# Halves of the array for the fifth product, and TensorE's steps in twos

## The chip, the cores and the metric

The kernel runs on one core of a Trainium2 chip. The metric is the device time of one execution in microseconds (us). Three runs of the kernel before took 2420.84 to 2422.33 us, median 2421.93 us.

## The reference

A causal convolution along the sequence with 7 taps, then two feed-forward layers without a residual. x is (4, 4096, 192): 16384 tokens of 192 channels. All is float32.

```
w = softmax(weight, axis=-1)                     # (8 heads, 7 taps); a head is 24 channels
x = conv(x, w)                                   # seven shifted copies of x, weighted by head
h = x @ moe_w_in;   g = h - tanh(h);        x = g @ moe_w_out     # 192 -> 2048 -> 192
h = x @ moe2_w_in;  r = max(h, 0); g = r*r; y = g @ moe2_w_out    # 192 -> 2048 -> 192
```

## The kernel before

The tokens are worked off in 32 tiles of 512. The hidden 2048 channels of a layer are 16 blocks of 128, and a step is two blocks (PER_STEP = 2), so that a layer has 8 steps. A round is one tile's layer 1 and, shifted by a tile, another's layer 2: 16 steps, k = 0 to 15. Rounds 2 to 30 are a hardware loop.

TensorE gets near float32 precision out of the type float32r by splitting each factor into a high part (hi, the value rounded to float32r) and a low part (lo, what is missing). A product of two numbers is then hi\*hi + hi\*lo + lo\*hi. A block of `h` needs the sum over 192 input channels. The first 128 channels take three matmuls: weight hi by activation hi, weight lo by activation hi, weight hi by activation lo (lines 275 to 277). The other 64 channels have their activation's hi part in rows 0 to 63 of the tile `a_rest` and the lo part in rows 64 to 127, and the weights' tile holds the 64 rows twice. So one matmul of 128 rows gives weight hi by both parts (line 284), and one more gives weight lo by both parts (line 285, the fifth product, called L285 below). Each of the five is 128 output rows by 512 tokens, and all of a block add up in one bank of PSUM. `ph` has two slots (step number modulo 2) of two banks each; `py` has the other four banks.

Per step, TensorE runs `into_hidden` (ten matmuls into `ph`), then the product out of the hidden channels of the step two before (`out_of_hidden_1`, ten matmuls of 512 columns, lines 314 to 318; or `out_of_hidden_2`, 16 of 384 and 192 columns, lines 335 and 337). `into_hidden` of step n waits until `g` of step n - 2 is there (`g_ready`), because that read the same slot of `ph`.

ScalarE takes `ph` through tanh or relu into `act` (line 424), VectorE makes `g` from `ph` and `act` (lines 575 and 577), ScalarE rounds `g` to `g_hi` (lines 418 and 437), VectorE takes the difference as `g_lo` (line 584). All these are 128x1024. `g_hi` and `g_lo` have two slots, and `round_g` waits until TensorE has used a slot (`g_used`).

Every engine works in the order that its own program gives, with other work between the steps at fixed places k: the seven taps of the next tile (VectorE, line 621, two instructions each at k = 6, 7, 8, 10, 11, 12), the rounding and splitting of the next layer's input (`round_in`, `round_mid` on ScalarE; `low_main`, line 590, and `low_rest`, line 597, on VectorE), the copy of layer 1's output (`copy_mid`, ScalarE, k = 9), and the copy and sum of the final output (`copy_res`, k = 1; `sum_res`, line 637). GpSimd splits the weights at the start only. SyncE issues the loads and stores. `copy` on ScalarE is line 418 for all its uses.

Of the kernel before, what the change touches and what calls it, by code (L numbers as in the profile page):

```python
# [51 lines left out]
DMA = 16  # L52
SQUARE = 32


def conv_ffn_ffn(nc, x, weight, w_in_1, w_out_1, w_in_2, w_out_2, out):
# [24 lines left out]
    q_cols, q_blocks = hidden // quarters, blocks // quarters  # L81
    q_steps = steps // quarters

    with ExitStack() as ctx:
# [42 lines left out]

# [50 lines left out]
        def _(sp):  # L178
# [22 lines left out]
            def store_y(t):  # L201
                sp.wait_ge(res_ready, 2 * (t + 1))
                rows = out[bass.ds(t * TILE, TILE), :].rearrange("(c p) d -> p c d", p=P)
                sp.dma_start(rows, y_out[:]).then_inc(y_stored, DMA)

# [63 lines left out]
        def _(pe):  # L269
            def main_products(layer, j, ops):  # L270
                hi, lo, w = a_hi[ops], a_lo[ops], win[layer]
                for b in range(PER_STEP):
                    dst = ph[:, j % 2, b]
                    f = slice((PER_STEP * j + b) * P, (PER_STEP * j + b + 1) * P)
                    nc.tensor.matmul(dst, w[:, 0, f], hi[:], start=True, stop=False)  # L275
# [3 lines left out]
            def rest_products(layer, j, ops):  # L279
                rest, w = a_rest[ops], win[layer]  # L280
                for b in range(PER_STEP):
                    dst = ph[:, j % 2, b]
                    f = slice((PER_STEP * j + b) * P, (PER_STEP * j + b + 1) * P)
                    nc.tensor.matmul(dst, w[:, 2, f], rest[:], start=False, stop=False)  # L284
                    mm = nc.tensor.matmul(dst, w[:, 3, f], rest[:], start=False, stop=True)  # L285
                mm.then_inc(h_ready, 1)

            def into_hidden(layer, j, n, split=None, tile=None, ops=None, first_use=False):


                pe.wait_ge(g_ready, n - 1)
                if first_use and j % q_steps == 0:
                    pe.wait_ge(weights_ready, 3 * (layer * quarters + j // q_steps) + 1)
                ops = layer if ops is None else ops
                if split is not None:
                    pe.wait_ge(split, 2 * tile + 1)
                main_products(layer, j, ops)
                if split is not None:
                    pe.wait_ge(split, 2 * tile + 2)
                rest_products(layer, j, ops)  # L300

            def out_of_hidden_1(j, n, first_use=False):
# [6 lines left out]
                for b in range(PER_STEP):  # L309
                    f = PER_STEP * j + b  # L310
                    hi = g_hi[:, j % 2, b * TILE:(b + 1) * TILE]
                    lo = g_lo[:, j % 2, b * TILE:(b + 1) * TILE]
                    first, final = f == 0, f == blocks - 1
                    nc.tensor.matmul(py[:, 0], w[:, f, 0:P], hi, start=first, stop=False)  # L314
                    nc.tensor.matmul(py[:, 0], w[:, f, P:2 * P], hi, start=False, stop=False)  # L315
                    nc.tensor.matmul(py[:, 1], w[:, f, 2 * P:2 * channels], hi, start=first, stop=False)  # L316
                    nc.tensor.matmul(py[:, 0], w[:, f, 0:P], lo, start=False, stop=final)  # L317
                    mm = nc.tensor.matmul(py[:, 1], w[:, f, 2 * P:2 * channels], lo, start=False, stop=final)  # L318
                mm.then_inc(g_used, 1)

            def out_of_hidden_2(j, n, after_mid=None, first_use=False):
# [5 lines left out]
                for c in (2, 3, 0, 1):  # L327
# [4 lines left out]
                    for b in range(PER_STEP):  # L332
                        f = PER_STEP * j + b
                        toks = slice(b * TILE + c * P, b * TILE + (c + 1) * P)
                        nc.tensor.matmul(py[:, c, 0:2 * channels], g_hi[:, j % 2, toks], wout[1][:, f, :],  # L335
                                         start=f == 0, stop=False)
                        mm = nc.tensor.matmul(py[:, c, 0:channels], g_lo[:, j % 2, toks],  # L337
                                              wout[1][:, f, 0:channels], start=False, stop=f == blocks - 1)
                mm.then_inc(g_used, 1)

            def round_of(t, base):


                peeled = isinstance(t, int)
                for k in range(2, 2 * steps + 2):
                    if peeled and t == 0 and k >= steps:
# [7 lines left out]
                    else:  # L354
                        start_next(t, k - 2 * steps, n)
                    if k - 2 < steps:
                        if k == 2:
# [14 lines left out]
            def start_next(t, j, n):  # L372

                if isinstance(t, int) and t == last:
                    split, tile = (mid_split, last) if j == 0 else (None, None)
                    into_hidden(1, j, n, split, tile, ops=0)
                else:
                    split, tile = (in_split, t + 1) if j == 0 else (None, None)
                    into_hidden(0, j, n, split, tile)

# [7 lines left out]

            pe.wait_ge(in_split, 1)
            pe.wait_ge(weights_ready, 1)  # L390
            main_products(0, 0, 0)
            main_products(0, 1, 0)
            pe.wait_ge(in_split, 2)
            rest_products(0, 0, 0)
            rest_products(0, 1, 0)
            pe.wait_ge(taps_ready, 1)
            round_of(0, 0)
            for j in range(2):
                start_next(0, j, steps + j)
                out_of_hidden_1(steps - 2 + j, steps - 2 + j, first_use=True)  # L400
# [5 lines left out]
            base = step_2(last)  # L406
            for k in range(2, steps + 2):
# [4 lines left out]
                out_of_hidden_2(k - 2, base + k - 2)  # L412


        @block.scalar
        def _(sc):
# [9 lines left out]
            def round_g(layer, j, n):  # L426
# [3 lines left out]
                else:  # L430
                    sc.wait_ge(act_ready, n + 1)
                if not (isinstance(n, int) and n < 2):
                    sc.wait_ge(g_used, n - 1)
                if layer == 0:
                    copy(g_hi[:, j % 2], g[:, j % 2], g_hi_ready)
                else:
                    nc.scalar.activation(g_hi[:, j % 2], act[:, j % 2], ACT.Square).then_inc(g_hi_ready, 1)  # L437

# [39 lines left out]
            def copy_mid(t):  # L478
                sc.wait_ge(g_used, step_1(t) + steps)
                if not (isinstance(t, int) and t == 0):  # L480
                    sc.wait_ge(mid_split, 2 * t)
                copy(mid_swap[0:REST, :], py[REST:P, 1], mid_copied)
                copy(mid_swap[REST:P, :], py[0:REST, 1], mid_copied)
                copy(mid[:, 0], py[:, 0], mid_copied)

            def round_mid(t, ops=1):
                sc.wait_ge(mid_copied, 3 * (t + 1))
                sc.wait_ge(mid_ready, t + 1)
                copy(a_hi[ops][:], mid[:, 0], mid_rounded)
                copy(a_rest[ops][:], mid[:, 1], mid_rounded)  # L490

# [77 lines left out]
        def _(ve):  # L569
# [11 lines left out]
            def low_g(j, n):  # L581
                ve.wait_ge(g_ready, n + 1)
                ve.wait_ge(g_hi_ready, n + 1)
                nc.vector.tensor_tensor(g_lo[:, j % 2], g[:, j % 2], g_hi[:, j % 2].bitcast(F32),  # L584
                                        ALU.subtract).then_inc(g_lo_ready, 1)

            def low_main(ops, full, rounded, split, t):

                ve.wait_ge(rounded, 2 * t + 1)
                nc.vector.tensor_tensor(a_lo[ops][:], full[:, 0], a_hi[ops][:].bitcast(F32),  # L590
                                        ALU.subtract).then_inc(split, 1)

            def low_rest(ops, full, rounded, split, t):

                ve.wait_ge(rounded, 2 * t + 2)
# [136 lines left out]
```

## Time and profile before

| what | value |
|---|---|
| median of the three runs | 2421.93 us |
| the profiled execution | 2421.18 us |
| its span | 2419.2 us |
| granted clock of TensorE, mean | 0.997 |
| TensorE matmuls | 11780 |
| VectorE busy | 1693.8 us (70%) |
| ScalarE busy | 1262.6 us (52%) |
| GpSimd busy | 68.1 us (3%) |

The profile comes from one execution, which lasted 2.0 us longer than its span, the time between its first and last recorded instruction. An engine's busy time is the union of its instructions' records. The records of successive matmuls overlap, so the time that one costs is the distance between the starts of two, not the length of its record.

### The profile page before, as it was taken

The page shows a single profiled execution, that of the slowest core. Times are in us where ns is not written, and L with a number is a line of the kernel's source. Part 1 is how long each engine was busy: PE and PEld are TensorE (multiplying, and loading weights), DVE is VectorE, ACT ScalarE, POOL GpSimd, SP SyncE. Part 2 cuts the span into 40 slices and gives each one's busy share as a digit, 9 for nine tenths or more (in the row PEclk, how much of TensorE's full clock was granted, in tenths as well). Part 3 has the DMA queues.
Part 4 walks back from the last instruction along what each step waited for, and adds up shares of the span by engine and source line. Part 5 has one row for each costly group of instructions (what it writes and reads, how often), then busy time and mean ns, then how long its engine had stood idle before and what let it go on. Part 6 is the DMA issues. An engine that isn't in the chain of part 4 may idle for free.

```text
span 2419.2 us, 31563 instructions
## 1 busy us (share of the span) xinstructions
PE 2385.6 (99%) x11780; PEld 2033.9 (84%) x11780; DVE 1693.8 (70%) x1702; ACT 1262.6 (52%) x1480; POOL 68.1 (3%) x55
## 2 busy tenths in 40 slices
PE   5999999999999999999999999999999999999999
PEld 4788888888888888888888888888888888888888
DVE  8767677677776676767767766777667677677755
ACT  3555555555555555555555555555555555555554
POOL 8200000000000000000000000000000000000000
PEclk9999999999999999999999999999999999999999
DMA  5100000000000000000000000000000000000000
GB/s 133 25 16 3 13 15 15 15 15 0 15 15 15 15 0 15 15 15 15 8 7 15 15 15 15 0 15 15 15 15 2 13 15 15 15 15 7 0 7 14
DMA packets 158754, 36.95 MB, mean 15 GB/s; under 512 B 136209, under 2 KB 156689, under 8 KB 158737
## 3 DMA queue, kind: packets, MB, share of 16 engines
q1 hardware_dynamic: 156624, 36.46, 6.9%
q10 hardware_dynamic: 2112, 0.26, 0.1%
q8 instruction: 11, 0.18, 0.0%
q14 instruction: 7, 0.05, 0.0%
HBM read 24.12 MB, written 12.58 MB: 15 GB/s over the span
## 4 chain that ended last, share of the span: by engine, by line
PE 97%; DVE 2%; ACT 0%; issue 0%; DMA 0%; SPq 0%; DVEq 0%; ACTq 0%
PE py L335 16%; PE ph L275 10%; PE ph L284 10%; PE ph L276 10%; PE ph L277 10%; PE ph L285 10%; PE py L337 7%; PE py L316 5%; PE py L315 5%; PE py L318 5%; PE py L317 5%; PE py L314 5%; DVE conv L621 1%; DVE g_lo L584 1%; DVE g L575 0%
## 5 line engine op out<-in xcount | busy, mean ns | idle before, releaser
L584 DVE TENSOR_TENSOR g_lo<-g,g_hi 128x1024 fp32r<-128x1024 f32 x512 | 633.4, 1237 | 270.1 <-ACT g_hi L418 139.0
L424 ACT ACTIVATE act<-ph 128x1024 f32<-128x1024 f32 x512 | 524.8, 1025 | 550.7 <-PE ph L285 550.7
L335 PE MATMUL py<-wout,g_hi 128*128 128x384 f32 x2048 | 597.8, 357 | 0.3 <-DVE g_lo L584 0.3
L337 PE MATMUL py<-wout,g_lo 128*128 128x192 f32 x2048 | 512.5, 250 | 0.0
L577 DVE SCALAR_TENSOR_TENSOR g<-ph,act 128x1024 f32<-128x1024 f32 x256 | 313.6, 1225 | 217.0 <-ACT act L424 217.0
L575 DVE TENSOR_TENSOR g<-ph,act 128x1024 f32<-128x1024 f32 x256 | 313.4, 1224 | 203.9 <-ACT act L424 203.9
L275 PE MATMUL ph<-a_hi,win 128*128 128x512 f32 x1024 | 410.9, 401 | 16.7 <-DVE a_lo L590 16.0
L437 ACT ACTIVATE g_hi<-act 128x1024 fp32r<-128x1024 f32 x256 | 272.3, 1064 | 286.2 <-PE py L337 201.4
L284 PE MATMUL ph<-a_rest,win 128*128 128x512 f32 x1024 | 409.3, 400 | 4.1 <-DVE a_rest L597 4.1
L276 PE MATMUL ph<-a_hi,win 128*128 128x512 f32 x1024 | 407.7, 398 | 0.0
L277 PE MATMUL ph<-a_lo,win 128*128 128x512 f32 x1024 | 406.5, 397 | 0.0
L285 PE MATMUL ph<-a_rest,win 128*128 128x512 f32 x1024 | 403.8, 394 | 0.0
L418 ACT ACTIVATE g_hi<-g 128x1024 fp32r<-128x1024 f32 x256 | 271.4, 1060 | 248.2 <-PE py L318 210.9
L337 PEld LDWEIGHTS py<-wout,g_lo 128*128 128x128 f32 x2048 | 390.6, 191 | 10.7
L335 PEld LDWEIGHTS py<-wout,g_hi 128*128 128x128 f32 x2048 | 385.6, 188 | 12.6 <-DVE g_lo L584 0.5
L621 DVE SCALAR_TENSOR_TENSOR conv<-x_turn,taps_of,conv 128x512 f32<-128x512 f32 x384 | 284.1, 780 | 0.5 <-ACT conv L446 0.2
L284 PEld LDWEIGHTS ph<-a_rest,win 128*128 128x128 f32 x1024 | 193.6, 189 | 53.6 <-DVE a_rest L597 4.5
L275 PEld LDWEIGHTS ph<-a_hi,win 128*128 128x128 f32 x1024 | 193.3, 189 | 53.2 <-DVE a_lo L590 11.7
L277 PEld LDWEIGHTS ph<-a_lo,win 128*128 128x128 f32 x1024 | 193.4, 189 | 45.0
L285 PEld LDWEIGHTS ph<-a_rest,win 128*128 128x128 f32 x1024 | 193.6, 189 | 44.3
L276 PEld LDWEIGHTS ph<-a_hi,win 128*128 128x128 f32 x1024 | 194.1, 190 | 35.6
L314 PE MATMUL py<-g_hi,wout 128*128 128x512 f32 x512 | 202.8, 396 | 2.7 <-DVE g_lo L584 2.7
(52 smaller groups left out, 1783.4 us busy)
## 6 DMA issues: line engine op xcount, KB each, us to landing
x_squares<-in_x SPq DMA_DIRECT2D x252, 64.0 KB, 2.2
out_y<-y_out SPq DMA_DIRECT2D x32, 384.0 KB, 2.7
raw_out<-in_moe_w_out SPq DMA_DIRECT2D x8, 384.0 KB, 4.6
raw_in<-in_moe_w_in SPq DMA_DIRECT2D x8, 256.0 KB, 3.4
raw_in<-in_moe_w_in SPq DMA_DIRECT2D x16, 128.0 KB, 3.8
x_squares<-in_x ACTq DMA_DIRECT2D x4, 64.0 KB, 2.9
taps_raw<-in_weight SPq DMA_DIRECT2D x1, 0.2 KB
```

The lines of the kernel that those rows point to most:

```text
L275: nc.tensor.matmul(dst, w[:, 0, f], hi[:], start=True, stop=False)
L276: nc.tensor.matmul(dst, w[:, 1, f], hi[:], start=False, stop=False)
L277: nc.tensor.matmul(dst, w[:, 0, f], lo[:], start=False, stop=False)
L284: nc.tensor.matmul(dst, w[:, 2, f], rest[:], start=False, stop=False)
L285: mm = nc.tensor.matmul(dst, w[:, 3, f], rest[:], start=False, stop=True)
L314: nc.tensor.matmul(py[:, 0], w[:, f, 0:P], hi, start=first, stop=False)
L335: nc.tensor.matmul(py[:, c, 0:2 * channels], g_hi[:, j % 2, toks], wout[1][:, f, :], start=f == 0, stop=False)
L337: mm = nc.tensor.matmul(py[:, c, 0:channels], g_lo[:, j % 2, toks], wout[1][:, f, 0:channels], start=False, stop=f == blocks - 1)
L424: nc.scalar.activation(act[:, j % 2], src, ACT.Relu if layer else ACT.Tanh).then_inc(act_ready, 1)
L575: ins = nc.vector.tensor_tensor(g[:, j % 2], src, act[:, j % 2], ALU.subtract)
L577: ins = nc.vector.scalar_tensor_tensor(out=g[:, j % 2], in0=src, scalar=0.0, in1=act[:, j % 2], op0=ALU.max, op1=ALU.mult)
L584: nc.vector.tensor_tensor(g_lo[:, j % 2], g[:, j % 2], g_hi[:, j % 2].bitcast(F32), ALU.subtract).then_inc(g_lo_ready, 1)
```

## The change

The fifth product no longer takes the lo half of the activation with it. A new tile `a_twin` holds the hi part of the 64 channels in rows 0 to 63 and again in rows 64 to 127. The fifth product of a step's first block uses rows 0 to 63 of weights and activation, that of its second block rows 64 to 127. Each writes its own bank. TensorE takes two steps at once: eight whole matmuls of step j, two half ones of step j, two half ones of step j + 1, eight whole ones of step j + 1, and then two steps of the product out of the hidden channels. `g_hi` and `g_lo` have four slots. ScalarE copies `a_rest` in 64 rows only and `a_twin` in 128. Some tiles share memory with the weights' staging buffers, so the first `copy_mid` waits for the end of the weights' splitting. The first product of all starts only when both parts of its operand are split.

```diff
+        a_twin = [sb(f"a{n}_twin", [P, TILE], F32R) for n in (1, 2)]
-        g_hi = sb("g_hi", [P, 2, PER_STEP * TILE], F32R)
-        g_lo = sb("g_lo", [P, 2, PER_STEP * TILE], F32R)
-        mid = sb("mid", [P, 2, TILE])
-        mid_swap = sb("mid_swap", [P, TILE])
-        res_low = sb("res_low", [P, chunks, channels])
-        y_out = sb("y_out", [P, chunks, channels])
+        g_hi = sb("g_hi", [P, G_BUFS, PER_STEP * TILE], F32R)
+        g_lo = sb("g_lo", [P, G_BUFS, PER_STEP * TILE], F32R)
+        mid, mid_swap = raw_in[:, 1], raw_in[:, 0, 0]
+        res_low, y_out = raw_out[:, 0], raw_out[:, 1]
...
+            def whole_products(layer, j, ops, first):
+                hi, lo, rest, w = a_hi[ops], a_lo[ops], a_rest[ops], win[layer]
                 for b in range(PER_STEP):
                     dst = ph[:, j % 2, b]
                     f = slice((PER_STEP * j + b) * P, (PER_STEP * j + b + 1) * P)
+                    nc.tensor.matmul(dst, w[:, 0, f], hi[:], start=first, stop=False)
                     nc.tensor.matmul(dst, w[:, 1, f], hi[:], start=False, stop=False)
                     nc.tensor.matmul(dst, w[:, 0, f], lo[:], start=False, stop=False)
+                    mm = nc.tensor.matmul(dst, w[:, 2, f], rest[:], start=False, stop=not first)
+                return mm
+
+            def half_products(layer, j, ops, first):
+                twin, w = a_twin[ops], win[layer]
+                for b in range(PER_STEP):
+                    f = slice((PER_STEP * j + b) * P, (PER_STEP * j + b + 1) * P)
+                    rows = slice(REST * b, REST * (b + 1))
+                    mm = nc.tensor.matmul(ph[:, j % 2, b], w[rows, 3, f], twin[rows, :], start=first, stop=not first)
+                return mm
...
-                main_products(layer, j, ops)
-                if split is not None:
                     pe.wait_ge(split, 2 * tile + 2)
-                rest_products(layer, j, ops)
+                whole_products(layer, j, ops, True)
+                half_products(layer, j, ops, False).then_inc(h_ready, 1)
+                if not (isinstance(n, int) and n < 2):
+                    pe.wait_ge(g_ready, n)
+                half_products(layer, j + 1, ops, True)
+                whole_products(layer, j + 1, ops, False).then_inc(h_ready, 1)
...
-                for k in range(2, 2 * steps + 2):
+                for k in range(2, 2 * steps + 2, 2):
...
-                        out_of_hidden_1(k - 2, n - 2, first_use=peeled and t == 0)
+                        for i in range(2):
+                            out_of_hidden_1(k - 2 + i, n - 2 + i, first_use=peeled and t == 0)
...
                         out_of_hidden_2(k - 2 - steps, n - 2, after_mid, first_use=peeled and t == 1)
+                        out_of_hidden_2(k - 1 - steps, n - 1, first_use=peeled and t == 1)
...
-            main_products(0, 0, 0)
-            main_products(0, 1, 0)
-            pe.wait_ge(in_split, 2)
-            rest_products(0, 0, 0)
-            rest_products(0, 1, 0)
             pe.wait_ge(taps_ready, 1)
+            into_hidden(0, 0, 0, in_split, 0, first_use=True)
             round_of(0, 0)
+            start_next(0, steps)
...
-                    sc.wait_ge(g_used, n - 1)
+                if not (isinstance(n, int) and n < G_BUFS):
+                    sc.wait_ge(g_used, n - G_BUFS + 1)
...
-                copy(a_rest[0][:], conv[:, 1], in_rounded)
+                copy(a_rest[0][0:REST, :], conv[0:REST, 1], in_rounded)
+                copy(a_twin[0][:], conv[:, 1], in_rounded)
...
+                if isinstance(t, int) and t == 0:
+                    sc.wait_ge(weights_ready, 3 * 2 * quarters)
...
-                copy(a_rest[ops][:], mid[:, 1], mid_rounded)
+                copy(a_rest[ops][0:REST, :], mid[0:REST, 1], mid_rounded)
+                copy(a_twin[ops][:], mid[:, 1], mid_rounded)
...
-                second = a_rest[ops][REST:P, :]
-                nc.vector.tensor_tensor(second, full[REST:P, 1], second.bitcast(F32),
+                nc.vector.tensor_tensor(a_rest[ops][REST:P, :], full[REST:P, 1], a_twin[ops][REST:P, :].bitcast(F32),
                                         ALU.subtract).then_inc(split, 1)
```

## Rows read from the trace of the kernel before

**Rows 1.** The page's part 1, busy time of each engine, its share and instructions.

```profile
PE 2385.6 (99%) x11780; PEld 2033.9 (84%) x11780; DVE 1693.8 (70%) x1702; ACT 1262.6 (52%) x1480; POOL 68.1 (3%) x55
```

**Rows 2.** The page's part 4, the chain that ended last.

```profile
PE 97%; DVE 2%; ACT 0%; issue 0%; DMA 0%; SPq 0%; DVEq 0%; ACTq 0%
```

**Rows 3.** Two stretches, start and middle: busy us (instructions) per engine, granted clock (PEclk), DMA.

```profile
core 0: us, PE busy (x) PEld busy (x) DVE busy (x) ACT busy (x) POOL busy (x), PEclk, DMA share, GB/s
0.00:70.00 70.00, 41.35 (x146) 31.11 (x147) 60.33 (x52) 24.80 (x37) 60.63 (x50) 0.92 0.54 128
1000.00:1074.50 74.50, 74.50 (x371) 63.59 (x370) 52.44 (x54) 39.59 (x47) 0.00 (x0) 1.00 0.06 12
```

**Rows 4.** Groups by line: instructions, busy us, mean ns | idle before, what ended it.

```profile
L285 PE MATMUL ph<-a_rest,win 128*128 128x512 f32 x1024 | 403.8, 394 | 0.0
...
L418 ACT ACTIVATE mid_swap<-py 64x512 f32<-64x512 f32 x64 | 37.9, 593 | 2.8 <-PE py L318 1.3
...
L418 ACT ACTIVATE res_low<-py 128x384 f32<-128x384 f32 x64 | 27.9, 489 | 44.7 <-PE py L337 44.7
...
L418 ACT ACTIVATE a_rest<-mid 128x512 fp32r<-128x512 f32 x32 | 19.9, 622 | 0.0
```

**Rows 5.** Timeline of one step pair's TensorE work: start us, us, engine, line.

```profile
1001.18 0.39 PE L285 MATMUL ph<-a_rest,win 128*128 128x512 f32 x1
1001.41 0.40 PE L314 MATMUL py<-g_hi,wout 128*128 128x512 f32 x1
...
1003.75 0.40 PE L275 MATMUL ph<-a_hi,win 128*128 128x512 f32 x1
...
1008.41 0.40 PE L275 MATMUL ph<-a_hi,win 128*128 128x512 f32 x1
```

**Rows 6.** Timeline, TensorE going on after it stood still.

```profile
46.48 0.47 PE L314 MATMUL py<-g_hi,wout 128*128 128x512 f32 x1 [1.50 <-DVE g_lo L584]
46.79 0.40 PE L315 MATMUL py<-g_hi,wout 128*128 128x512 f32 x1
```

**Rows 7.** Timeline of one step on ScalarE and VectorE.

```profile
1001.61 1.03 ACT L424 ACTIVATE act<-ph 128x1024 f32<-128x1024 f32 x1 [1.21 <-PE ph L285]
1002.67 1.23 DVE L577 SCALAR_TENSOR_TENSOR g<-ph,act 128x1024 f32<-128x1024 f32 x1 [0.94 <-ACT act L424]
1003.81 1.41 DVE L621 SCALAR_TENSOR_TENSOR conv<-x_turn,taps_of,conv 128x512 f32<-128x512 f32 x2
1004.00 1.06 ACT L437 ACTIVATE g_hi<-act 128x1024 fp32r<-128x1024 f32 x1 [1.37 <-PE py L318]
1005.17 1.23 DVE L584 TENSOR_TENSOR g_lo<-g,g_hi 128x1024 fp32r<-128x1024 f32 x1
```

**Rows 8.** Timeline of the start: the operands of the first product.

```profile
25.22 0.63 ACT L418 ACTIVATE a_rest<-conv 128x512 fp32r<-128x512 f32 x1 [6.06 <-DVE conv L621]
25.88 0.75 DVE L597 TENSOR_TENSOR a_rest<-conv,a_rest 64x512 fp32r<-64x512 f32 x1 [0.69 <-ACT a_rest L418]
26.68 0.80 PE L284 MATMUL ph<-a_rest,win 128*128 128x512 f32 x1 [4.05 <-DVE a_rest L597]
27.28 0.63 PE L285 MATMUL ph<-a_rest,win 128*128 128x512 f32 x1
27.71 0.63 PE L284 MATMUL ph<-a_rest,win 128*128 128x512 f32 x1
28.80 1.02 ACT L424 ACTIVATE act<-ph 128x1024 f32<-128x1024 f32 x1 [2.95 <-PE ph L285]
```

**Rows 9.** Timeline of the start: the second tile's operands, and GpSimd's last instruction.

```profile
67.37 1.75 DVE L590 TENSOR_TENSOR a_lo<-conv,a_hi 128x512 fp32r<-128x512 f32 x1
69.15 1.10 DVE L597 TENSOR_TENSOR a_rest<-conv,a_rest 64x512 fp32r<-64x512 f32 x1
69.27 0.58 PE L275 MATMUL ph<-a_hi,win 128*128 128x512 f32 x1 [4.33 <-DVE a_lo L590]
...
76.86 0.74 POOL L264 TENSOR_TENSOR wout<-raw_out,wout 128x256 fp32r<-128x256 f32 x1
```

More of the change, by code:

```diff
@@ L53 @@
 SQUARE = 32
+G_BUFS = 4
 def conv_ffn_ffn(nc, x, weight, w_in_1, w_out_1, w_in_2, w_out_2, out):
@@ L82, in conv_ffn_ffn @@
     q_steps = steps // quarters
+    assert q_cols == TILE and q_blocks == chunks
     with ExitStack() as ctx:
@@ L203, in store_y @@
                 rows = out[bass.ds(t * TILE, TILE), :].rearrange("(c p) d -> p c d", p=P)
-                sp.dma_start(rows, y_out[:]).then_inc(y_stored, DMA)
+                sp.dma_start(rows, y_out).then_inc(y_stored, DMA)
             sp.dma_start(taps_raw[:], weight).then_inc(taps_loaded, DMA)
@@ L274, in main_products @@
                     f = slice((PER_STEP * j + b) * P, (PER_STEP * j + b + 1) * P)
-                    nc.tensor.matmul(dst, w[:, 0, f], hi[:], start=True, stop=False)
+                    nc.tensor.matmul(dst, w[:, 0, f], hi[:], start=first, stop=False)
                     nc.tensor.matmul(dst, w[:, 1, f], hi[:], start=False, stop=False)
                     nc.tensor.matmul(dst, w[:, 0, f], lo[:], start=False, stop=False)
-            def rest_products(layer, j, ops):
-                rest, w = a_rest[ops], win[layer]
+                    mm = nc.tensor.matmul(dst, w[:, 2, f], rest[:], start=False, stop=not first)
+                return mm
+            def half_products(layer, j, ops, first):
+                twin, w = a_twin[ops], win[layer]
                 for b in range(PER_STEP):
-                    dst = ph[:, j % 2, b]
                     f = slice((PER_STEP * j + b) * P, (PER_STEP * j + b + 1) * P)
-                    nc.tensor.matmul(dst, w[:, 2, f], rest[:], start=False, stop=False)
-                    mm = nc.tensor.matmul(dst, w[:, 3, f], rest[:], start=False, stop=True)
-                mm.then_inc(h_ready, 1)
+                    rows = slice(REST * b, REST * (b + 1))
+                    mm = nc.tensor.matmul(ph[:, j % 2, b], w[rows, 3, f], twin[rows, :], start=first, stop=not first)
+                return mm
             def into_hidden(layer, j, n, split=None, tile=None, ops=None, first_use=False):
-                pe.wait_ge(g_ready, n - 1)
-                if first_use and j % q_steps == 0:
+                if not (isinstance(n, int) and n < 2):
+                    pe.wait_ge(g_ready, n - 1)
+                if first_use:
                     pe.wait_ge(weights_ready, 3 * (layer * quarters + j // q_steps) + 1)
@@ L295, in into_hidden @@
                 if split is not None:
-                    pe.wait_ge(split, 2 * tile + 1)
-                main_products(layer, j, ops)
-                if split is not None:
                     pe.wait_ge(split, 2 * tile + 2)
-                rest_products(layer, j, ops)
+                whole_products(layer, j, ops, True)
+                half_products(layer, j, ops, False).then_inc(h_ready, 1)
+                if not (isinstance(n, int) and n < 2):
+                    pe.wait_ge(g_ready, n)
+                half_products(layer, j + 1, ops, True)
+                whole_products(layer, j + 1, ops, False).then_inc(h_ready, 1)
             def out_of_hidden_1(j, n, first_use=False):
@@ L310, in out_of_hidden_1 @@
                     f = PER_STEP * j + b
-                    hi = g_hi[:, j % 2, b * TILE:(b + 1) * TILE]
-                    lo = g_lo[:, j % 2, b * TILE:(b + 1) * TILE]
+                    hi = g_hi[:, j % G_BUFS, b * TILE:(b + 1) * TILE]
+                    lo = g_lo[:, j % G_BUFS, b * TILE:(b + 1) * TILE]
                     first, final = f == 0, f == blocks - 1
@@ L334, in out_of_hidden_2 @@
                         toks = slice(b * TILE + c * P, b * TILE + (c + 1) * P)
-                        nc.tensor.matmul(py[:, c, 0:2 * channels], g_hi[:, j % 2, toks], wout[1][:, f, :],
+                        nc.tensor.matmul(py[:, c, 0:2 * channels], g_hi[:, j % G_BUFS, toks], wout[1][:, f, :],
                                          start=f == 0, stop=False)
-                        mm = nc.tensor.matmul(py[:, c, 0:channels], g_lo[:, j % 2, toks],
+                        mm = nc.tensor.matmul(py[:, c, 0:channels], g_lo[:, j % G_BUFS, toks],
                                               wout[1][:, f, 0:channels], start=False, stop=f == blocks - 1)
@@ L354, in round_of @@
                     else:
-                        start_next(t, k - 2 * steps, n)
+                        start_next(t, n)
                     if k - 2 < steps:
@@ L370, in round_of, with start_next @@
                         out_of_hidden_2(k - 2 - steps, n - 2, after_mid, first_use=peeled and t == 1)
-            def start_next(t, j, n):
+                        out_of_hidden_2(k - 1 - steps, n - 1, first_use=peeled and t == 1)
+            def start_next(t, n):
                 if isinstance(t, int) and t == last:
-                    split, tile = (mid_split, last) if j == 0 else (None, None)
-                    into_hidden(1, j, n, split, tile, ops=0)
-                else:
-                    split, tile = (in_split, t + 1) if j == 0 else (None, None)
-                    into_hidden(0, j, n, split, tile)
+                    into_hidden(1, 0, n, mid_split, last, ops=0)
+                else:
+                    into_hidden(0, 0, n, in_split, t + 1)
             pe.wait_ge(head_of_ready, 5)
@@ L406, in _ @@
             base = step_2(last)
-            for k in range(2, steps + 2):
+            for k in range(2, steps + 2, 2):
                 if k < steps:
@@ L411, in _ @@
                     pe.wait_ge(res_ready, 2 * last)
-                out_of_hidden_2(k - 2, base + k - 2)
+                for i in range(2):
+                    out_of_hidden_2(k - 2 + i, base + k - 2 + i)
         @block.scalar
@@ L431, in round_g @@
                     sc.wait_ge(act_ready, n + 1)
-                if not (isinstance(n, int) and n < 2):
-                    sc.wait_ge(g_used, n - 1)
+                if not (isinstance(n, int) and n < G_BUFS):
+                    sc.wait_ge(g_used, n - G_BUFS + 1)
                 if layer == 0:
-                    copy(g_hi[:, j % 2], g[:, j % 2], g_hi_ready)
+                    copy(g_hi[:, j % G_BUFS], g[:, j % 2], g_hi_ready)
                 else:
-                    nc.scalar.activation(g_hi[:, j % 2], act[:, j % 2], ACT.Square).then_inc(g_hi_ready, 1)
+                    nc.scalar.activation(g_hi[:, j % G_BUFS], act[:, j % 2], ACT.Square).then_inc(g_hi_ready, 1)
             def copy_x_main(t):
@@ L583, in low_g @@
                 ve.wait_ge(g_hi_ready, n + 1)
-                nc.vector.tensor_tensor(g_lo[:, j % 2], g[:, j % 2], g_hi[:, j % 2].bitcast(F32),
+                nc.vector.tensor_tensor(g_lo[:, j % G_BUFS], g[:, j % 2], g_hi[:, j % G_BUFS].bitcast(F32),
                                         ALU.subtract).then_inc(g_lo_ready, 1)
             def low_main(ops, full, rounded, split, t):
-                ve.wait_ge(rounded, 2 * t + 1)
+                ve.wait_ge(rounded, 3 * t + 1)
                 nc.vector.tensor_tensor(a_lo[ops][:], full[:, 0], a_hi[ops][:].bitcast(F32),
```

7 lines of the change are left out of this document (1 added, 6 removed).

## The prediction

> **What bounds the kernel now.** I read the busy times first: TensorE has 2385.6 of 2419.2 us, VectorE 70% [rows 1]. Matmul records overlap, so that share alone proves little. The chain of waits is the second view: 97% of it is on TensorE, VectorE has 2% [rows 2]. The stretches are the third. In one tile's 74.5 us in the middle TensorE is never idle, VectorE has 52.4 us and ScalarE 39.6, at the full granted clock, 2.4 GHz; in the first 70 us TensorE has only 41.35 [rows 3]. So from about 70 us on only what TensorE spends counts, as long as the others keep up; before that the order in which VectorE's results arrive counts.
>
> What a matmul costs is read from the timeline: the next starts 0.23 us after (1001.18, 1001.41), and 20 in a row take 1008.41 - 1003.75 = 4.66 us, 0.233 each [rows 5]. The 394 ns of L285's record are its length with the way through the array [rows 4]. Taking the record for the cost would overrate this change by 1.7 times.
>
> **The change part by part.** The sum is made on the profiled execution, 2421.2 us (0.7 under the median).
>
> *Fifth products.* There are 1024 [rows 4], and 1024 afterwards; none goes. Four of them (two steps) lie in one run, so there are 256 runs. What they now cost depends on whether two halves run beside each other. They read different rows of SBUF and of the array and write different banks, so nothing in the kernel orders them. No row shows such a pair, so its bounds are one spacing (fully beside each other) and two (one behind the other). I take one: 256 x 2 x 0.233 = **119.3 us less**. The other end is nothing saved, and is a rival. The Trainium skill, "TensorE: Matmul & The Clock Gate", Part 3 (packing small matmuls), says that matmuls on different row groups run at once, starting about 4 ns apart. By it the saving would be the same less 2 us; no run here shows it yet.
>
> *Going over between whole and half arrays.* Each run of four is entered and left once, 512 times in all. Below: nothing, since the next matmul can't start before the last column is in. Above: TensorE is emptied and restarted. Emptying is the record less the spacing, 0.395 - 0.233 = 0.16 us [rows 4, 5]. A restart shows where TensorE stood still: L314 starts at 46.48, the next at 46.79, 0.31 instead of 0.233, so 0.08 us for weights that couldn't be loaded behind another matmul [rows 6]. Together 0.24 us, 512 x 0.24 = 123 us, which would eat up all that is saved. The nearest row is the restart, 0.08; of the 0.16 I add a quarter, since the end of a record is modelled and not all of the way need be empty. I take 0.12 us: 512 x 0.12 = **61.4 us more**.
>
> *TensorE in twos, with the wait for `g` of the odd step in the middle.* I lay one pair out from its start T, with the distances of one step of before: last fifth matmul to ScalarE 0.43 (1001.18 to 1001.61), `act` to `g` 1.06, `g` to `g_hi` 1.33, `g_hi` to `g_lo` 1.17, `g_lo` 1.23 [rows 5, 7]. Into `ph`: 16 x 0.233 + 2 x 0.233 + 2 x 0.12 = 4.44 us, out of it 20 x 0.233 = 4.66: a pair takes 9.10 instead of 9.32 us. The even step's last half starts at T + 1.99, its `act` at 2.42, `g` is done at 4.71 and `g_lo` at 7.2 (two taps, 1.41 us, lie between and are done at 6.0). ScalarE takes the odd step after that `g_hi`, at 5.9; VectorE makes its `g` from 7.2 to 8.4 and its `g_lo` by 11.0, taps included. TensorE wants the even slot of `ph` again at T + 9.10 (4.4 us to spare), the odd one at T + 9.10 + 2.2 = 11.3 (2.9 to spare), the first `g_lo` at 13.5 (6 to spare). Nothing stalls: **0 us**. What is cover here is the 2.9 us; each microsecond beyond it would cost one per pair, 256 in all. Queued behind that wait are the half products of the odd step, then everything of the pair, and for them wait ScalarE's next `act` and VectorE's next `g`.
>
> *Four slots for `g_hi` and `g_lo`.* `g_hi` of a step is written at T + 4.8, and with two slots it would wait for the product two steps before, which now ends only at T + 4.44 + 2.33 = 6.8. Four slots take that wait away; it is part of the 0 above and no gain of its own, since ScalarE's waits end nothing now.
>
> *More copies.* Twice a tile the 128-row copy (622 ns) becomes a 64-row one (593 ns as the half-height `mid_swap` shows) and a 128-row one [rows 4]: 64 x 0.59 = 38 us more on ScalarE, which has 35 of 74.5 us free [rows 3]. In the pair k = 0, 1 the three copies let `g_hi` start at T + 5.0 and the odd `g` end at about 8.7. There ScalarE also waits for the last product of layer 2 before `res_low` (44.7 us over 32 tiles before [rows 4]), now until T + 9.1; only the odd `g_lo` comes after it, at 12.3, and it is wanted at 15.9. **0 us**.
>
> *The start.* The first product of all used to begin when only the main part was split, and just the fourth and fifth were left at 26.68. Now all waits for the second part, and that comes 0.59 us later through the added copy [rows 8]. Until tanh, 28.80 - 26.68 = 2.12 us passed for four matmuls. Now it is ten, two beside each other: the first 0.60, seven at 0.43, the entry of the halves (0.12 or some more at this clock), and the record of 0.63, so 4.4 us. tanh starts 0.6 + 2.3 = 2.9 us later. From there to 69.27 VectorE's chain sets the pace: TensorE stood 4.33 us there for the second tile's operands (67.37, 69.15) [rows 9] and GpSimd worked 60.6 of 70 us beside VectorE [rows 3]. Bounds: 0, if that chain has as much air in the new order, and 6, if TensorE's stops before the odd steps add to it. I take **3 us more**. The first `copy_mid` now waits for GpSimd, whose last instruction ends at 77.6 [rows 9]; it can't run before 79 anyway, as two steps in and two out follow 69.27. The end of the kernel keeps its order, 0.
>
> Sum: 2421.2 - 119.3 + 61.4 + 3 = 2366.3, and as a median 0.7 more: **2367 us**.
>
> **The rivals.**
>
> *A, going over costs hardly anything* (0.03 us, all of it hidden under the streaming matmul): 2421.9 - 119.3 + 15.4 + 3 = 2321 us. For it: two neighbouring matmuls overlap by 0.16 us of their records now [rows 5]. Against: none of them changes the shape of the array.
>
> *B, TensorE is emptied each time* (0.22 to 0.24 us): 2421.9 - 119.3 + 3 + 512 x 0.22 to 0.24 = 2418 to 2428 us. For it: a matmul that goes in by rows 0 to 63 alone uses the way out of the array differently, and what is on its way must be out of it. Against: the restart row has 0.08 alone. The Trainium skill, "TensorEngine Tiling (Array Packing)", Tiling Modes, says that changing the mode, not merely the tile, drains TensorE. Whether by emptying it means all 0.16 us no row says.
>
> *C, slower: the halves of a pair don't run beside each other.* Place: the four half products. They cost 4 x 0.233 as before, and going over, at 0.08 to 0.12 us, comes on top: 2421.9 + 3 + 41 to 61 = 2466 to 2486 us. It decides from the point where a run of four saves less than 2 x 0.12 + 0.01 = 0.25 us of its 0.93. For it: the edit removes no instruction, and no row shows two matmuls that share time other than at their ends. That the change doesn't do what it says is this case too. Against: rows and banks are disjoint.
>
> *D, the odd step's `g` comes late* because VectorE and ScalarE serve both steps of a pair in order. Place: the wait in the middle. At 0.15 us per pair on average, 38 us: 2405. Against: the 2.9 us of air.
>
> **How the numbers follow.** Forecast (0.07 to 0.17 us each time, 2341 to 2393): 0.44. A: 0.22. B: 0.14. C: 0.14. D: 0.06. About 0.2% (5 us) is what can be told from no change here. Faster takes the forecast, A, D and a sliver of B: 0.73; same takes B's middle: 0.06; slower takes the rest of B and all of C: 0.21. The floor of the range is the saving whole and going over nearly free, 2308; above it reaches over B and up to C's foot, 2455, and leaves out most of C. The likeliest case's own range is 2341 to 2393.
>
> **What would show it.** In the timeline of a pair the four half records should come as two pairs of nearly equal starts; starts 0.23 us apart are C. The distance from the last whole matmul's start to the first half's, less 0.233, is the price of going in; the same behind the halves is that of coming back; 0.12 each is my figure. A tile's stretch should have shrunk from 74.5 to 72.7 us. Among the waits, TensorE on VectorE's `g` should have nothing beyond the first 70 us, else D. tanh of step 0 should start at 31.7, and the second tile's first matmul at about 72. The forecast is wrong if halves overlap by less than a half, or if going over costs less than 0.07 or more than 0.17 us.

## The result and the profile after

The changed kernel takes 2407.97 us (median of 4 runs, 2406.73 to 2409.3), beside 2421.9 us before: 13.9 us or 0.6% less, ratio 0.9943 with the 95% interval [0.9931, 0.9954]. The forecast was 2367 us. The sign was right, the gain a quarter of what was forecast.

The page of the changed kernel, parts 1 and 4, answers to [rows 1, 2]:

```profile
PE 2363.9 (98%) x11780; PEld 1896.7 (79%) x11780; DVE 1670.3 (69%) x1702; ACT 1287.4 (54%) x1544; POOL 66.8 (3%) x55
PE 97%; DVE 2%; ACT 0%; issue 0%; DMA 0%; SPq 0%; DVEq 0%
```

TensorE still ends 97% of the chain, with as many matmuls as before. ScalarE has 64 instructions more, the copies, and 25 us more work. So the other engines have not taken over. TensorE itself needs longer than the forecast gave it. Its timeline in the middle of the execution shows where (start us, us, engine, line; x4 means four instructions merged into one row):

```profile
999.34 0.40 PE L276 MATMUL ph<-a_hi,win 128*128 128x512 f32 x1
...
1000.97 0.39 PE L279 MATMUL ph<-a_rest,win 128*128 128x512 f32 x1
1001.29 0.30 PEld L287 LDWEIGHTS ph<-a_twin,win 64*128 64x128 f32 x4 [0.36 <-issue]
1001.29 0.73 PE L287 MATMUL ph<-a_twin,win 64*128 64x512 f32 x4
1001.95 0.19 PEld L276 LDWEIGHTS ph<-a_hi,win 128*128 128x128 f32 x1 [0.36 <-issue]
1001.95 0.50 PE L276 MATMUL ph<-a_hi,win 128*128 128x512 f32 x1
1002.28 0.40 PE L277 MATMUL ph<-a_hi,win 128*128 128x512 f32 x1
...
1008.58 0.39 PE L276 MATMUL ph<-a_hi,win 128*128 128x512 f32 x1
```

A pair of steps begins at 999.34 and the next at 1008.58: 9.24 us, where 40 spacings of 0.233 took 9.32 [rows 5]. Here the starts are to be followed. The last whole matmul starts at 1000.97, and the first half not 0.233 later but 0.32: 0.09 us lost. Its weights then load in the open, and so do those of the first whole matmul behind the halves: 1001.95 to 1002.28 is 0.33, 0.10 lost. From the first half to that whole matmul 0.66 us pass, 0.19 more than two spacings; that is again 0.10 for weights and 0.09 for the wait. Together 0.38 us per run of four halves, against a saving of 0.466.

That the four come as two pairs is seen when the view ends at 1001.30. Two of the four records have begun by then:

```profile
1001.29 0.50 PE L287 MATMUL ph<-a_twin,win 64*128 64x512 f32 x2
```

The start of the changed kernel, from its timelines, answers to [rows 8, 9]:

```profile
26.56 2.65 DVE L600 TENSOR_TENSOR a_rest<-conv,a_twin 64x512 fp32r<-64x512 f32 x1 [1.22 <-ACT a_twin L418]
26.32 2.34 POOL L256 TENSOR_TENSOR win<-raw_in,win 128x1024 fp32r<-128x1024 f32 x1
29.35 0.77 PE L276 MATMUL ph<-a_hi,win 128*128 128x512 f32 x1 [23.14 <-DVE a_rest L600]
33.87 1.03 ACT L424 ACTIVATE act<-ph 128x1024 f32<-128x1024 f32 x1 [7.34 <-PE ph L287]
40.40 0.49 PE L287 MATMUL ph<-a_twin,win 64*128 64x512 f32 x2 [1.57 <-DVE g L579]
54.30 0.49 PE L287 MATMUL ph<-a_twin,win 64*128 64x512 f32 x2 [2.85 <-DVE g L579]
77.17 0.76 PE L276 MATMUL ph<-a_hi,win 128*128 128x512 f32 x1 [4.64 <-DVE a_rest L600]
```

The second tile's first matmul comes at 77.17 instead of 69.27, 7.9 us late. From there to the end of the span 2328.9 us are left, against 2349.9 before: the loop gives 21.0 us in 252 pairs of steps, 0.083 each. 21.0 less 7.9 is 13.1, the difference of the two spans.

### The profile page after: what moved, and what is told of

It is laid out like the page before. It is cut to its first block, busy times and chain, and to the rows that moved or that the text cites. A ratio compares the mean times of both kernels' runs of the same rounds, so it can differ in the third digit from the quotient of the medians.

```text
span 2406.1 us, 31568 instructions
## 1 busy us (share of the span) xinstructions
PE 2363.9 (98%) x11780; PEld 1896.7 (79%) x11780; DVE 1670.3 (69%) x1702; ACT 1287.4 (54%) x1544; POOL 66.8 (3%) x55
## 4 chain that ended last, share of the span: by engine, by line
PE 97%; DVE 2%; ACT 0%; issue 0%; DMA 0%; SPq 0%; DVEq 0%
PE py L340 17%; PE ph L276 12%; PE ph L278 10%; PE ph L277 10%; PE ph L279 10%; PE py L342 7%; PE ph L287 7%; PE py L322 5%; PE py L321 5%; PE py L323 5%; PE py L319 5%; PE py L320 5%; DVE conv L624 1%; DVE g_lo L588 1%; DVE g L579 0%
## 5 line engine op out<-in xcount | busy, mean ns | idle before, releaser
L340 PE MATMUL py<-wout,g_hi 128*128 128x384 f32 x2048 | 589.5, 357 | 0.0
L276 PE MATMUL ph<-a_hi,win 128*128 128x512 f32 x1024 | 436.2, 426 | 27.8 <-DVE a_rest L600 27.8
L279 PE MATMUL ph<-a_rest,win 128*128 128x512 f32 x1024 | 406.4, 397 | 0.0
L277 PE MATMUL ph<-a_hi,win 128*128 128x512 f32 x1024 | 406.3, 397 | 0.0
L279 PEld LDWEIGHTS ph<-a_rest,win 128*128 128x128 f32 x1024 | 193.4, 189 | 46.6
L319 PE MATMUL py<-g_hi,wout 128*128 128x512 f32 x512 | 203.0, 396 | 0.0
L320 PE MATMUL py<-g_hi,wout 128*128 128x512 f32 x512 | 202.8, 396 | 0.0
L321 PE MATMUL py<-g_hi,wout 128*128 128x512 f32 x512 | 202.6, 396 | 0.0
```

The costliest lines, as they stand in the source:

```text
L276: nc.tensor.matmul(dst, w[:, 0, f], hi[:], start=first, stop=False)
L279: mm = nc.tensor.matmul(dst, w[:, 2, f], rest[:], start=False, stop=not first)
L340: nc.tensor.matmul(py[:, c, 0:2 * channels], g_hi[:, j % G_BUFS, toks], wout[1][:, f, :], start=f == 0, stop=False)
```

## The experiments

Two theories stood after the comparison. **S**: halves run fully beside each other, and each change between whole and half arrays costs 0.19 us, 512 times. **H**: going in and out cost 0.19 us together, and the other 0.19 us of a run is lost because halves overlap only in part. A third, **T**, was that taking steps in twos costs by itself. The first four ran on one chip with the kernel before at 2421.42 us.

**Whole fifth products, steps still in twos** (whole_twos)

```diff
-  mm = nc.tensor.matmul(ph[:, j % 2, b], w[rows, 3, f], twin[rows, :], start=first, stop=not first)
+  mm = nc.tensor.matmul(ph[:, j % 2, b], w[:, 3, f], a_rest[ops][:], start=first, stop=not first)
```

> The changed kernel with the fifth product on all 128 rows again (a_rest, lo weights); steps still in twos, four slots, new copies. Theory S (each change between whole and half arrays costs 0.19 us: 0.09 before the first half can start and 0.10 for weights loaded in the open, the same on the way back): nothing changes shape, so the loop is as before and only the start's loss of 7.9 us stays: 2428 to 2431 us. Rival T (taking steps in twos itself costs TensorE time in the loop): up to 0.38 us per pair of steps stay, to 2527 us.

Measured 2429.4 us (ratio 1.0031 [1.0018, 1.0043]). The two rows that carry it, the page's first line and the second tile's first matmul:

```profile
span 2427.9 us, 31568 instructions
77.53 0.77 PE L276 MATMUL ph<-a_hi,win 128*128 128x512 f32 x1 [4.27 <-DVE a_rest L600]
```

From 77.53 to the end are 2350.4 us, 0.5 more than before. So steps in twos cost nothing in the loop, and all that this kernel loses it loses in the start. T falls.

**Both blocks' halves on the same rows** (same_rows)

```diff
-                    rows = slice(REST * b, REST * (b + 1))
+                    rows = slice(0, REST)
```

> The changed kernel with both blocks' half products on rows 0 to 63, so that no two halves can run beside each other; the rest as in the changed kernel. Theory S (halves are fully side by side, a run of four costs 2 spacings of 0.233 plus 0.38 for going in and out): two spacings more per run, 256 x 0.466 = 119 us: 2527 us. Rival H (the changes of shape cost 0.19 together, and the other 0.19 us is that halves overlap only partly or load their weights in the open, 0.33 per pair of halves): 4 x 0.33 instead of 2 x 0.33, 256 x 0.66 = 169 us: 2577 us.

Measured 2523.77 us, 115.8 more than the changed kernel. The timeline of one run:

```profile
1006.86 0.39 PE L279 MATMUL ph<-a_rest,win 128*128 128x512 f32 x1
1007.18 0.75 PEld L287 LDWEIGHTS ph<-a_twin,win 64*128 64x128 f32 x4 [0.36 <-issue]
1007.18 1.19 PE L287 MATMUL ph<-a_twin,win 64*128 64x512 f32 x4
1008.30 0.50 PE L276 MATMUL ph<-a_hi,win 128*128 128x512 f32 x1
```

Going in is unchanged (0.32). From the first half to the whole matmul behind it 1.12 us pass instead of 0.66, 0.46 or two spacings more. With the same rows halves follow each other at 0.233; with different rows two take the time of one. This is what runs side by side are worth, 116 us of 119 worked out.

**Runs of two halves** (runs_of_two)

```diff
-                half_products(layer, j + 1, ops, True)
-                whole_products(layer, j + 1, ops, False).then_inc(h_ready, 1)
+                whole_products(layer, j + 1, ops, True)
+                half_products(layer, j + 1, ops, False).then_inc(h_ready, 1)
```

> The changed kernel with the odd step's half products behind its whole ones, so that runs of four halves become two runs of two, and the array changes shape four times per pair of steps instead of twice. Theory S: 512 x 0.19 = 97 us more: 2505 us. Rival H (going in and out 0.19 together per run, 0.33 per pair of halves): 256 x 0.19 = 49 us more: 2457 us.

Measured 2507.05 us, 99.1 more than the changed kernel: 512 further changes of shape at 0.194 us. Timeline:

```profile
1001.43 0.40 PE L279 MATMUL ph<-a_rest,win 128*128 128x512 f32 x1
1001.76 0.49 PE L287 MATMUL ph<-a_twin,win 64*128 64x512 f32 x2
1002.18 0.50 PE L276 MATMUL ph<-a_hi,win 128*128 128x512 f32 x1
1002.51 0.40 PE L277 MATMUL ph<-a_hi,win 128*128 128x512 f32 x1
```

Starts 0.33, 0.42 and 0.33 apart: one pair of halves is 0.233 and both changes are 0.38, whatever the length of the run. In this form the halves would have made the kernel 3.5% slower; the run of four is what lets them gain at all.

**Every half twice** (eight_halves). `half_products` is called twice for each step, so a run has eight halves and the fifth product counts twice in the output.

> The changed kernel with every half product issued twice, so that the fifth product counts double in the output: a run is eight halves, with as many changes of shape. Theory S: two pairs more at 0.233, 256 x 0.466 = 119 us: 2527 us. Rival H: two pairs at 0.33, 169 us: 2577 us.

Measured 2524.36 us, 116.4 more. Timeline:

```profile
1008.05 0.39 PE L279 MATMUL ph<-a_rest,win 128*128 128x512 f32 x1
1008.37 1.19 PE L287 MATMUL ph<-a_twin,win 64*128 64x512 f32 x8
1009.49 0.50 PE L276 MATMUL ph<-a_hi,win 128*128 128x512 f32 x1
```

Eight halves take from 1008.37 to 1009.49 what four on the same rows took, 1.12 us. H falls in all three: it wanted 2577, 2457 and 2577.

The next four ran on another chip, with the kernel before at 2422.03 us.

**No fifth products** (no_fifth). The calls of `half_products` are left out, so the output lacks weight lo by activation hi of the 64 channels.

> The changed kernel without any fifth product, so that weight lo by activation hi of the 64 channels is missing in the output. Theory S: a run of four halves costs 2 x 0.233 + 0.38 = 0.85 us, all on the path, 217 us in all: 2191 us. Rival (VectorE and ScalarE are close behind, with 2.9 us of air for the odd g that a shorter pair shrinks to 2.0): they take over in the pairs with other work and 20 us or more stay: 2210 us or more.

Measured 2191.67 us, 216.3 less than the changed kernel: 0.845 us per run of four, of which 0.466 is work. The waits of this kernel (who waited for whom: us, times, longest) say that nothing else has become the bound:

```profile
PE ph L276 <- DVE g L577: 5.4, 3, 2.4
```

TensorE waits three times for `g`, at 38.96, 50.02 and 61.78 us, all in the start, though a pair is 0.85 us shorter still. 2.6 of the 216.3 us are won in the start, where the second tile begins at 74.55 instead of 77.17. The loop alone gives 0.852 us per pair, so 0.193 for each change.

**Two slots for g_hi and g_lo** (two_slots)

```diff
-G_BUFS = 4
+G_BUFS = 2
```

> The changed kernel with two slots of g_hi and g_lo instead of four. Laid out from one pair's start T: g_hi of the even step waits until T + 6.9 for its slot, g of the odd step then ends at T + 10.4 instead of 8.4, wanted at T + 11.5: the wait is still covered, 2408 to 2411 us. Rival (the slots are what makes the twos possible): TensorE waits for the odd g in the pairs with other work, 1 us in half of them: 2408 + 128 = 2536 us.

Measured 2408.63 us, the same as with four. The waits:

```profile
ACT g_hi L418 <- PE py L323: 352.4, 96, 5.5
PE ph L287 <- DVE g L579: 6.6, 2, 4.6
```

ScalarE now waits hundreds of microseconds for its slots, and TensorE still waits for `g` only twice, in the start. Four slots cover nothing that isn't covered anyway.

**The start as before** (single_start): round 0 with 128-row fifth products, one step at a time, its main products on the first split part.

```diff
+            pe.wait_ge(in_split, 1)
+            pe.wait_ge(weights_ready, 1)
+            main_alone(0)
+            main_alone(1)
+            pe.wait_ge(in_split, 2)
+            rest_alone(0)
+            rest_alone(1)
             pe.wait_ge(taps_ready, 1)
-            into_hidden(0, 0, 0, in_split, 0, first_use=True)
-            round_of(0, 0)
+            for k in range(2, steps):
+                pe.wait_ge(g_ready, k - 1)
...
+                main_alone(k)
+                rest_alone(k)
+                out_of_hidden_1(k - 2, k - 2, first_use=True)
```

> The changed kernel with round 0 (layer 1 of the first tile) as before: main products as soon as the main part is split, fifth products on 128 rows, one step at a time; in twos from the second tile's first product on. Theory P (the start loses 7.9 us: 5.1 by the first h, 1.7 by TensorE waiting for the odd step's g, 1.1 by waiting for both split parts): the first two come back but for the 0.5 us of the added copy, so 2402 us. Rival G (the start's loss is GpSimd's load on VectorE, which falls elsewhere when VectorE's work moves, and stays whatever TensorE's order): 2406 to 2408 us.

**And both split waits everywhere** (single_start_split): with a split operand, the six main products wait for its first part, the fourth products for its second.

> As single_start, and in each first step of a layer the six main products start on the first split part, the fourth products wait for the second. Theory P: the 1.1 us of the second tile's start come back, 0 elsewhere since those waits are over long before: 2401 us. Rival: nothing, 2402 us.

Measured 2405.38 us (2401.17 to 2406.88) and 2404.89 us (2403.57 to 2405.87): 3 us came back, where 6 to 7 were expected. The profiled execution of the first was its fastest, 4 us under its others. First single_start, then single_start_split:

```profile
26.50 0.90 DVE L626 TENSOR_TENSOR a_rest<-conv,a_twin 64x512 fp32r<-64x512 f32 x1 [1.22 <-ACT a_twin L444]
26.93 2.70 POOL L256 TENSOR_TENSOR win<-raw_in,win 128x1024 fp32r<-128x1024 f32 x1
71.18 0.77 PE L276 MATMUL ph<-a_hi,win 128*128 128x512 f32 x1 [5.46 <-DVE a_rest L626]
```

```profile
27.10 2.65 DVE L641 TENSOR_TENSOR a_rest<-conv,a_twin 64x512 fp32r<-64x512 f32 x1 [1.22 <-ACT a_twin L459]
26.86 2.34 POOL L256 TENSOR_TENSOR win<-raw_in,win 128x1024 fp32r<-128x1024 f32 x1
32.97 1.22 DVE L620 TENSOR_TENSOR g<-ph,act 128x1024 f32<-128x1024 f32 x1 [1.84 <-ACT act L465]
71.22 2.82 DVE L635 TENSOR_TENSOR a_lo<-conv,a_hi 128x512 fp32r<-128x512 f32 x1
70.30 3.19 POOL L256 TENSOR_TENSOR win<-raw_in,win 128x1024 fp32r<-128x1024 f32 x1
74.19 0.77 PE L277 MATMUL ph<-a_hi,win 128*128 128x512 f32 x1 [5.15 <-DVE a_lo L635]
```

Where VectorE's `low_rest` starts ahead of GpSimd's subtraction it takes 0.90 us. Where it starts behind, it takes 2.65 and ends 0.55 us after GpSimd's instruction (29.75 and 29.20). The changed kernel is the second case (26.56 behind 26.32), the kernel before the first (25.88, 0.75 us long [rows 8]). The Trainium skill, "SBUF — State Buffer", Who interferes with whom, says that VectorE and GpSimd share one pair of ports as an exclusive lock; these rows agree. In the kernel before the same clash fell on the next tap, at a place where TensorE had its operand already; in the changed kernel that tap took 0.71:

```profile
27.30 2.12 DVE L621 SCALAR_TENSOR_TENSOR conv<-x_turn,taps_of,conv 128x512 f32<-128x512 f32 x1
```

The two executions differ in more than `low_rest`. From the first `g` to the end of the second tile's `a_lo` VectorE needs 39.3 us in single_start (30.61 to 69.91), as in the kernel before (29.85 to 69.12), but 41.1 in single_start_split (32.97 to 74.04). The changed kernel, with steps in twos, needs 41.0 (34.93 to 75.89). So those 1.7 us are not TensorE's stops before the odd steps, as theory P had it, since single_start_split takes one step at a time and loses them too. They come from VectorE's instructions that are longer where GpSimd works beside them, such as `a_lo` with 2.82 us instead of 1.75 [rows 9]. That is what rival G says of the start, though in the profiled execution of single_start this loss is absent. The four other executions of single_start, 2405.34 to 2406.88 us, have no profile; that they are the second case is likely from their times but not shown.

**The twin's copy first** (twin_first), beside single_start_split once more (split_again), the kernel before at 2422.32 us:

```diff
                 pe.wait_ge(split, 2 * tile + 2)
+                pe.wait_ge(in_rounded if split is in_split else mid_rounded, 3 * tile + 3)
...
+                copy(a_twin[0][:], conv[:, 1], in_rounded)
                 copy(a_rest[0][0:REST, :], conv[0:REST, 1], in_rounded)
-                copy(a_twin[0][:], conv[:, 1], in_rounded)
...
-                ve.wait_ge(rounded, 3 * t + 3)
+                ve.wait_ge(rounded, 3 * t + 2)
```

> As single_start_split, with the copy into a_twin ahead of the one into a_rest, VectorE's low_rest waiting for the twin alone, and TensorE for the a_rest copy as well. Theory L (in the start the added copy pushes low_rest behind the start of GpSimd's subtraction at 26.2 to 26.9 us, and the two instructions lock each other out, 2.65 instead of 0.75 us): low_rest starts 0.6 us earlier, ahead of GpSimd's, takes 0.75 to 0.9, and what follows comes 2.4 us earlier: 2402 to 2403 us, against 2405 of single_start_split. Rival (its length hangs on the data or on the twin as input): 2.65 us again and 2405 us.

> single_start_split once more, beside twin_first on one chip: 2404 to 2406 us, with low_rest at 2.65 us where it starts behind GpSimd's subtraction and at 0.9 where it starts ahead of it.

Measured 2402.08 us (2399.1 to 2404.1; ratio 0.9911 [0.9896, 0.9927]) and 2404.75 us. First twin_first, then split_again:

```profile
25.49 2.71 DVE L667 SCALAR_TENSOR_TENSOR conv<-x_turn,taps_of,conv 128x512 f32<-128x512 f32 x1
28.90 0.69 DVE L643 TENSOR_TENSOR a_rest<-conv,a_twin 64x512 fp32r<-64x512 f32 x1 [0.69 <-ACT a_twin L461]
24.99 2.66 POOL L256 TENSOR_TENSOR win<-raw_in,win 128x1024 fp32r<-128x1024 f32 x1
```

```profile
26.53 2.65 DVE L641 TENSOR_TENSOR a_rest<-conv,a_twin 64x512 fp32r<-64x512 f32 x1 [1.21 <-ACT a_twin L459]
26.30 2.34 POOL L256 TENSOR_TENSOR win<-raw_in,win 128x1024 fp32r<-128x1024 f32 x1
```

The median lies where it was expected, 2402 to 2403 us, but that is luck: no single run does. Two took 2399.1 and 2400.18 us, the other two, one of them profiled, 2403.98 and 2404.1, and the intervals of twin_first and split_again overlap. `low_rest` is short, 0.69 us, so its length doesn't hang on the twin as input, as single_start's 0.90 had shown. But it didn't come earlier. In this execution GpSimd's subtraction had begun at 24.99, and it is the tap before `low_rest` that is locked out: 2.71 us long from 25.49, it ends 0.55 us after GpSimd's instruction. The clash has moved to another instruction ahead of the operand, and tanh starts at 31.76 us, in split_again at 31.35. The start of GpSimd's work shifts from one execution to the next (24.99 here, 26.30 and 26.86 in the two executions of the kernel beside it). So neither the gain of 2.7 us nor the way to it is shown. twin_first has the lowest median found, 20.2 us under the kernel before.

## Why the prediction was wrong

- **What bounds the kernel** held: TensorE's spacing of 0.233 us, not the record of 0.394, is the cost, and it makes up 97% of the chain in the changed kernel too.
- **The saving of 119.3 us** held. no_fifth gives 0.845 us for a run, same_rows puts side by side at 116 us, and the timeline has two pairs of halves in two spacings.
- **Going over, taken as 0.12 us, failed, and it decides the miss.** It is 0.19 (runs_of_two 0.194; no_fifth (0.845 - 0.466) / 2 = 0.19): 512 x 0.19 = 97 us instead of 61.4, 36 of the 41 us between forecast and result. Both of its terms were too low. Weights in the open are 0.10, where the restart row gave 0.08 [rows 6]. There the weights had begun to load 0.03 us ahead of the matmul's record, so the distance between two matmuls showed only a part:

```profile
46.45 0.19 PEld L314 LDWEIGHTS py<-g_hi,wout 128*128 128x128 f32 x1 [1.92 <-issue]
```

  Of the way out of the array, 0.16 us at most, the prediction took a quarter, 0.04, because the restart row, which has none of it, was the nearest; it is 0.09, more than half. The bounds, 0 to 0.24, held the value. Half of the emptying with the weights as read, 0.16, would have been nearer, and the prediction's own sign of being wrong, more than 0.17 us for a change, came true.
- **Rival B**, the array emptied each time, was the nearest in mechanism, though it put the price at 0.22 to 0.24 and the result at 2418 us and more. Going over costs 80% of its ceiling of 0.24. Its price adds emptying and weights up, but the half's weights begin to load at 1001.29, and the record of the whole matmul before it ends only at 1001.36. So the two overlap by 0.07 us. Whether the array is quite empty when the half's first column goes in, these rows don't show, as the ends are modelled. The rule of the Trainium skill in "TensorEngine Tiling (Array Packing)", Tiling Modes, that a change of mode drains the array, agrees so far: 0.09 us of waiting and 0.10 us of weights at each change, and none where only the rows change within a run.
- **Rival C** (halves not side by side) is refuted by the timeline and by same_rows, **rival A** by runs_of_two, **rival D** by the waits: TensorE waits for the odd `g` twice, at 40.40 and 54.30, in the start alone. That D's 2405 us is the number nearest to the result is chance. From the waits of the changed kernel:

```profile
PE ph L287 <- DVE g L579: 4.4, 2, 2.8
```

- **Steps in twos at 0 us in the loop** held (whole_twos). The layout of a pair did too: `act` of the even step at T + 2.42 was forecast and is 2.49 after the pair's start at 999.34, the odd step's `g` ends at T + 8.4 as laid out. These two come from the timelines of ScalarE and VectorE in the changed kernel:

```profile
1001.83 1.03 ACT L424 ACTIVATE act<-ph 128x1024 f32<-128x1024 f32 x1 [2.28 <-PE ph L287]
1006.50 1.22 DVE L581 SCALAR_TENSOR_TENSOR g<-ph,act 128x1024 f32<-128x1024 f32 x1
```

- **Four slots** were called no gain of their own. two_slots bears it out, more plainly than the text had it: they aren't needed even to keep the cover. **The copies** at 0 us held too; they cost ScalarE 25 us instead of 38, off the path.
- **The start, taken as 3 us with 6 as its upper bound, failed.** It is 7.9 in the profiled execution, in three parts. tanh comes 5.1 us later instead of 2.9. Ten matmuls instead of four cost 2.4 of that and the added copy with its shift 0.7, about as forecast; 1.9 are `low_rest` at 2.65 instead of 0.75 us, locked out by GpSimd, whose work stood in [rows 3] and was not laid against the moved instruction. Then `g` loses a further 1.7 us by the fourth step. The prediction had put such a loss down to TensorE's stops before the odd steps. The stops are there, but off the path: what grows is the length of VectorE's instructions beside GpSimd's. The last part is 1.1 us of waiting for both split parts at the second tile, which the sum had only for the first. First two rows of the kernel before, then those of the changed one:

```profile
36.66 1.56 DVE L584 TENSOR_TENSOR g_lo<-g,g_hi 128x1024 fp32r<-128x1024 f32 x1 [1.20 <-ACT g_hi L418]
39.28 3.72 DVE L621 SCALAR_TENSOR_TENSOR conv<-x_turn,taps_of,conv 128x512 f32<-128x512 f32 x3
```

```profile
41.54 2.92 DVE L588 TENSOR_TENSOR g_lo<-g,g_hi 128x1024 fp32r<-128x1024 f32 x1 [1.20 <-ACT g_hi L418]
41.00 2.39 POOL L256 TENSOR_TENSOR win<-raw_in,win 128x1024 fp32r<-128x1024 f32 x1
45.52 4.27 DVE L624 SCALAR_TENSOR_TENSOR conv<-x_turn,taps_of,conv 128x512 f32<-128x512 f32 x3
```

  `g_lo` of the second step is 1.36 us longer and the three taps 0.55; `g_lo` of the first step is 0.2 shorter. That is the 1.7.

## What to carry to other kernels

A change of the array's shape between matmuls costs about 0.19 us here, four fifths of a 512-column matmul, at each side of the run. Halves of the array pay only in runs: a run of four gains 0.466 - 0.38 = 0.086 us, and cut into two runs of two it costs 0.39 us more (99 us in all). Count the changes before the savings. And when an instruction of one engine moves by half a microsecond, lay it against what the other user of its ports runs there, not only against its own queue. A clash that is moved away from one instruction can fall on the one before it.

## What the runs showed of the hardware beyond that

- Two matmuls of 64 rows on different rows and banks take the time of one: both have begun by 1001.30, and eight take 1.12 us with the way in of the weights and the way out, as long as four on the same rows. The Trainium skill, "TensorE: Matmul & The Clock Gate", Part 3, says that matmuls on different row groups run at once; the two records that start at 1001.29 agree.
- On the same 64 rows, four matmuls with four sets of weights still follow at one spacing each (1.12 us = 4 x 0.233 + 0.19): their weights load behind the matmul that runs. Only the first of a run loads in the open.
- A VectorE subtraction over 64x512 takes 0.69 us beside an idle GpSimd (the median of the loop), 0.69 to 1.10 beside other work of GpSimd in the start, and 2.65 if GpSimd's subtraction over 128x1024 has started just before.
